# Storing the last tile of a fused attention and feed-forward kernel in three parts

## The diff under test

The sums of the last tile are taken in another order in the last three blocks, so that `acc[0]`, `acc[1]` and `acc[2]` end one after the other, each with a semaphore of its own. Each is copied when it is done (VectorE 0 and 2, ScalarE 1) and stored by a DMA of its own (256 KB in place of one of 768 KB). The semaphore `out_stored` is made outside the phases, and SyncE's wait for the last stores is moved from the end of the first block to behind the branch (and to the start of the general path). The other five tiles are treated as before.

```diff
                 acc=acc, gate=(gate0, gate1), val=(val0, val1), total=total)
 
 
+
+OUT_STORED = 16 * (STEPS2 + KT)
+
+
 def second_phase(nc, ctx, y1, w_gate, w_val, w_down, rms_g, outT, tag, t, consts, up_w, first=None):
 
     def sem(name):
@@ -1161,7 +1165,8 @@
     g_lo_done = sem("g_lo_done")
     down_done = sem("down_done")
     out_dve, out_act = sem("out_dve"), sem("out_act")
-    out_stored = sem("out_stored")
+    out_stored = first["out_stored"] if first else sem("out_stored")
+    last_down, last_out = [[sem(f"last_{n}{k}") for k in range(KT)] for n in ("down", "out")]
     passed = sem("passed")
 
     up_parts = [] if first else [(w_gate, flat(wg_hi), flat(wg_lo)), (w_val, flat(wv_hi), flat(wv_lo))]
@@ -1175,7 +1180,16 @@
         sp.dma_start(y_in[par][:, :, :], y1[:, :, bass.ds(s * GT2, GT2)])\
           .then_inc(y_loaded[par], 16)
 
+    def sp_last(sp, s):
+
+        for k in range(KT):
+            sp.wait_ge(last_out[k], 1)
+            sp.dma_start(outT[s, :, k, :], out_sb[:, k, :]).then_inc(out_stored, 16)
+
     def sp_step(sp, s, prep, par):
+        if not prep:
+            sp_last(sp, s)
+            return
         if not isinstance(s, int):
             sp_load(sp, s + 2, par)
         sp_wait(sp, out_dve, s + 1, passed)
@@ -1236,6 +1250,11 @@
                 act_rms(act, s + 1)
             if prep and i == 8:
                 act_x_hi(act, s + 1, 1 - par)
+        if not prep:
+            act.wait_ge(out_stored, 16 * s + 16)
+            act.wait_ge(last_down[1], 1)
+            nc.scalar.activation(out_sb[:, 1, :], acc[1][:, :], ACT.Copy).then_inc(last_out[1], 1)
+            return
         act.wait_ge(down_done, s + 1)
         act.wait_ge(out_stored, 16 * s + 16)
         for k in (1, 2):
@@ -1255,25 +1274,31 @@
                 dve_norm(dve, s + 1, 1 - par)
             if prep and i == 9:
                 dve_x_lo(dve, s + 1, 1 - par)
+        if not prep:
+            dve.wait_ge(out_stored, 16 * s + 16)
+            dve.wait_ge(last_down[0], 1)
+            nc.vector.tensor_copy(out_sb[:, 0, :], acc[0][:, :]).then_inc(last_out[0], 1)
+            dve.wait_ge(last_down[2], 1)
+            nc.vector.tensor_copy(out_sb[:, 2, :], acc[2][:, :]).then_inc(last_out[2], 1)
+            return
         dve.wait_ge(down_done, s + 1)
         dve.wait_ge(out_stored, 16 * s + 16)
         nc.vector.tensor_copy(out_sb[:, 0, :], acc[0][:, :]).then_inc(out_dve, 1)
 
-    def pe_down(pe, s, i):
-
-
-        pe.wait_ge(g_lo_done, s * NF2 + i + 1)
+    def pe_down(pe, s, i, ks=range(KT), last=None):
+        if 0 in ks:
+            pe.wait_ge(g_lo_done, s * NF2 + i + 1)
         if i % 2 == 0:
             pe.wait_ge(w_cut, n_w_up + i // 2 + 1)
         if first and i == 0:
             pe.wait_ge(y1_copied, KT * STEPS)
-        for k in range(KT):
+        for k in ks:
             for w, x in ((wd_hi, g_hi), (wd_hi, g_lo), (wd_lo, g_hi)):
-                last = nc.tensor.matmul(acc[k][:, :], w[:, i, k * P:(k + 1) * P], x[:, i % LAG, :],
-                                        start=(i == 0 and w is wd_hi and x is g_hi),
-                                        stop=(i == NF2 - 1 and w is wd_lo))
+                mm = nc.tensor.matmul(acc[k][:, :], w[:, i, k * P:(k + 1) * P], x[:, i % LAG, :],
+                                      start=(i == 0 and w is wd_hi and x is g_hi),
+                                      stop=(i == NF2 - 1 and w is wd_lo))
         if i == NF2 - 1:
-            last.then_inc(down_done, 1)
+            mm.then_inc(last or down_done, 1)
 
     def pe_step(pe, s, prep, par):
         pe.wait_ge(x_lo_done, s + 1)
@@ -1294,8 +1319,17 @@
                 last.then_inc(done, 1)
             if prep and i == 4:
                 pe_sum(pe, s + 1)
-        for i in range(NF2 - LAG, NF2):
-            pe_down(pe, s, i)
+        if prep:
+            for i in range(NF2 - LAG, NF2):
+                pe_down(pe, s, i)
+        else:
+
+            pe_down(pe, s, NF2 - 3)
+            pe_down(pe, s, NF2 - 2, (0, 1))
+            pe_down(pe, s, NF2 - 1, (0,), last_down[0])
+            pe_down(pe, s, NF2 - 2, (2,))
+            pe_down(pe, s, NF2 - 1, (1,), last_down[1])
+            pe_down(pe, s, NF2 - 1, (2,), last_down[2])
 
     def pool_step(pool, s, prep, par):
         if prep:
@@ -1339,7 +1373,8 @@
             sp_load(sp, 1, 1)
             load_w(sp)
         run(sp, sp_step)
-        sp.wait_ge(out_stored, 16 * STEPS2 + 16)
+        if not first:
+            sp.wait_ge(out_stored, OUT_STORED)
 
     def gpsimd(pool):
         pool_sum(pool, 0)
@@ -1614,21 +1649,28 @@
     y1 = nc.dram_tensor("y1", [P, KT, B * S], F32).ap()
     flag = nc.dram_tensor("flag", [1, 1], I32).ap()
     own = attention_tensors(nc)
+    ending = ExitStack()
+    out_stored = ending.enter_context(nc.semaphore("s_out_stored"))
     with ExitStack() as ctx:
         up_w = up_weights(nc, ctx, "s")
         consts = second_consts(nc, ctx, "s")
         with ExitStack() as over:
             later = second_tensors(nc, over, "s")
         first = {n: ctx.enter_context(nc.semaphore(f"f_{n}")) for n in ("up_done", "down_done", "y1_copied", "y1_stored")}
+        first["out_stored"] = out_stored
         second = second_phase(nc, ctx, y1, w_gate, w_val, w_down, rms_g, outT, "s", later, consts, up_w, first)
         first_phase(nc, aP, qP, kP, vP, w_in, w_out, y1, flag, own, up_w, w_gate, w_val, first, second)
 
     unsafe = nc.values_load(flag[0:1, 0:1], min_val=0, max_val=1)
     with nc.If(unsafe != 0):
+        nc.sync.wait_ge(out_stored, OUT_STORED)
         att = nc.dram_tensor("att", [B, E, S], F32).ap()
         general_attention(nc, aT, qkT, qkv, att)
         general_first_phase(nc, w_in, w_out, y1, att)
         second_alone(nc, y1, w_gate, w_val, w_down, rms_g, outT, "t")
+
+    nc.sync.wait_ge(out_stored, OUT_STORED)
+    ending.close()
 
 
 def kernel(q, k, v, a_re, a_im, moe_w_in, moe_w_out, moe2_w_gate, moe2_w_val, moe2_w_out, moe2_rms_g):
```

## The computation

```python
def _moe2_ref(x, w_gate, w_val, w_out, rms_g):
    rms = np.sqrt(np.mean(x * x, axis=-1, keepdims=True) + 1e-06)
    xn = x / rms * rms_g
    g = xn @ w_gate                       # 384 -> 1536
    silu = g * (1.0 / (1.0 + np.exp(-g)))
    val = xn @ w_val                      # 384 -> 1536
    return (silu * val @ w_out).astype(np.float32)   # 1536 -> 384
```

## Where the time went without the edit

| what | before |
|---|---|
| median of 3 runs | 1133.48 us (1131.44 to 1136.27) |
| profiled execution: time, span | 1134.46 us, 1132.9 us |
| TensorE (PE) busy | 1008.5 us, 89% |
| VectorE (DVE) busy | 685.9 us, 61% |
| ScalarE (ACT) busy | 514.1 us, 45% |
| mean granted TensorE clock | 0.994 |

### One profiled run, no edit

One profiled execution on the slowest core, in us unless ns is written; L12 is line 12 of the kernel. 1 busy time (PEld: TensorE's weight loads), 2 busy tenths in 40 slices (PEclk: granted clock), 3 DMA queues, 4 the chain that ended last, 5 costly groups with the idle time before them and its releaser, 6 DMA issues.

```text
span 1132.9 us, 14938 instructions
## 1 busy us (share of the span) xinstructions
PE 1008.5 (89%) x5832; PEld 908.2 (80%) x5832; DVE 685.9 (61%) x1207; ACT 514.1 (45%) x816; POOL 34.9 (3%) x34
## 2 busy tenths in 40 slices
PE   0035599999999999999999989999999999999996
PEld 0024599999999999999999988888888888888885
DVE  4988889989898998998634653423324224232221
ACT  5423466575765756655545752323233232222211
POOL 0000000000000000000000006000000000000000
PEclk9999999999999999999999999999999999999998
DMA  5356461724527245371621522010010100000000
GB/s 181 84 153 196 122 185 42 233 89 139 176 71 230 57 141 174 84 203 34 201 60 58 173 73 88 1 56 1 1 56 0 54 1 0 28 1 1 28 1 30
DMA packets 76473, 99.24 MB, mean 88 GB/s; under 512 B 4723, under 2 KB 60019, under 8 KB 75379
## 3 DMA queue, kind: packets, MB, share of 16 engines
q1 hardware_dynamic: 69266, 81.80, 24.2%
q10 hardware_dynamic: 7136, 16.52, 4.2%
HBM read 65.28 MB, written 33.03 MB: 87 GB/s over the span
## 4 chain that ended last, share of the span: by engine, by line
PE 63%; DVE 16%; DMA 8%; ACT 7%; issue 4%; ACTq 1%; SPq 0%; POOL 0%; DVEq 0%
PE s_val L1291 13%; PE s_gate L1291 13%; PE s_acc L1272 13%; PE f_acc L308 9%; PE f_up L299 8%; DMA f_big<-aP 4%; PE f_turn L804 2%; DMA kd<-f_kpk 2%; DVE f_ramp L722 1%; DMA f_qT<-qd 1%; DVE f_prd L563 1%; DVE f_prd L620 1%; DVE f_g_lo L727 1%; PE f_turn L835 1%; PE f_turn L822 1%
## 5 line engine op out<-in xcount | busy, mean ns | idle before, releaser
L1249 DVE TENSOR_TENSOR s_silu<-s_silu,s_val 128x512 f32<-128x512 f32 x72 | 49.5, 687 | 233.7 <-PE s_val L1291 233.7
L308 PE MATMUL f_acc<-f_g_hi,f_wo_hi 128*128 128x384 f32 x384 | 134.0, 349 | 5.3 <-DVE f_g_lo L727 5.3
L299 PE MATMUL f_up<-f_x_hi,f_wi_hi 128*128 128x384 f32 x384 | 132.4, 345 | 7.0 <-DVE f_x_lo L717 7.0
L299 PE MATMUL f_up<-f_x_hi,f_wi_lo 128*128 128x384 f32 x384 | 130.0, 339 | 0.0
L299 PE MATMUL f_up<-f_x_lo,f_wi_hi 128*128 128x384 f32 x384 | 129.8, 338 | 0.0
L308 PE MATMUL f_acc<-f_g_hi,f_wo_lo 128*128 128x384 f32 x384 | 129.1, 336 | 0.0
L308 PE MATMUL f_acc<-f_g_lo,f_wo_hi 128*128 128x384 f32 x384 | 129.1, 336 | 0.0
L1232 ACT ACTIVATE s_g_hi<-s_silu 128x512 fp32r<-128x512 f32 x72 | 45.5, 632 | 159.0 <-DVE s_silu L1249 159.0
L511 ACT ACTIVATE f_g_hi<-f_ramp 128x384 fp32r<-128x384 f32 x128 | 67.0, 523 | 94.3 <-DVE f_ramp L722 80.7
L1230 ACT ACTIVATE s_silu<-s_gate 128x512 f32<-128x512 f32 x72 | 43.0, 597 | 131.4 <-PE s_gate L1291 131.4
L504 ACT ACTIVATE f_ramp<-f_up,f_consts 128x384 f32<-128x384 f32 x128 | 73.4, 573 | 52.3 <-PE f_up L299 48.1
(11 more groups left out here) (120 smaller groups left out, 2118.4 us busy)
## 6 DMA issues: line engine op xcount, KB each, us to landing
qd<-f_qpk SPq DMA_DIRECT2D x24, 384.0 KB, 3.5
kd<-f_kpk SPq DMA_DIRECT2D x24, 384.0 KB, 4.0
f_kT<-kd SPq DMA_DIRECT2D x24, 384.0 KB, 3.6
f_qT<-qd SPq DMA_DIRECT2D x24, 384.0 KB, 4.4
f_big<-aP ACTq DMA_DIRECT2D x6, 1152.0 KB, 8.7
f_kk<-kP SPq DMA_DIRECT2D x8, 576.0 KB, 5.4
f_qraw<-qP SPq DMA_DIRECT2D x24, 192.0 KB, 3.8
f_v<-vP SPq DMA_DIRECT2D x24, 192.0 KB, 4.7
```

The lines of the kernel that those rows point to most:

```text
L299: last = nc.tensor.matmul(dst, w[:, i, k, :], xs[:, k, :], start=(k == 0 and w is wi[0] and xs is x[0]), stop=(k == KT - 1 and w is wi[1]))
L308: last = nc.tensor.matmul(acc[k][:, :], w[:, i, k * P:(k + 1) * P], g[:, t % LAG, :], start=(i == 0 and w is wo[0] and g is g_hi), stop=(i ...
L1249: nc.vector.tensor_tensor(silu[:, i % LAG, :], silu[:, i % LAG, :], ps_val[i % 2][:, :], ALU.mult)\
```

## Forecast, written ahead of the run

It took the serial tail behind the last matmul, with TensorE idle, as all the change touches: 3.5 us saved up to the drain, less a few tenths, net 3.3 us; predicted 1130.2 us, between 1127.7 and 1132.8 us.

## Measured

Change in run time: -0.24%.

| | before | after |
|---|---|---|
| median of 22 runs each | 1133.32 us (1128.62 to 1136.27) | 1130.10 us (1127.10 to 1136.08) |
| ratio after / before | | 0.9976, 95% interval 0.9966 to 0.9986 |
| profiled execution: time, span | 1134.46 us, 1132.9 us | 1132.15 us, 1130.6 us |
| mean granted TensorE clock | 0.994 | 0.982 |

The change takes 3.2 us off the median, 0.28%. The ratio in the table is not formed from the two medians and says 0.24% (0.14 to 0.34%, or 1.6 to 3.9 us); its interval does not reach 1. Both granted clocks are ordinary ones: timed runs of either kernel show 0.98 to 1.00, and in this profile the clock is lower in the first phase alone, far ahead of the changed code.

A forecast was written before the change was run, and what follows sets the result against it.

The forecast's parts named there:

- The sum: Tail behind the last matmul: 3.5 us off up to the drain, a few tenths set against it, net 3.3 us less.
- The end of TensorE does not move: Matmul phases: the matmuls stay the same in number, so TensorE should end at the same time as before.
- The shorter last copy, 0.4 us: Behind the last matmul: one VectorE copy of 0.69 us replaces ScalarE's two copies of 1.09 us, saving 0.4 us.
- SyncE's end-of-block drain near 1.1 us behind the last matmul: End of first block: third store issued near 1123.6 us, taking 0.34 us; drain near 1123.9 us in place of 1127.4 us.
- Drain to end, 5.5 us and a few tenths for sharing: Ending: drain to end costs 5.5 us; a few tenths more for added waits, issues and DMA engines shared with the stores.
- The last store is hidden: Behind the branch: the last store, 3.3 us from issue to wait's end, lands at about 1127 us, before the ending needs it.
- The strongest way to the other side: Ending: drain or flag load waits until stores land, longer ending costs another 0.5 us, giving 1134.0 us; no chance of its own.

## Afterwards

### Why the prediction was right

The main cause of the gain is that the wait for the last store no longer stands in the open. Before, SyncE waited 2.8 us for it ahead of the block's end, with every other engine idle; after, it waits 0.5 us behind the branch, while TensorE's own branch of 4.2 us is running and sets the end. With the wait moved alone, all else as before, the stretch from the last matmul to the end fell from 10.1 to 7.6 us; with the whole change it fell to 6.7 us. The medians of those kernels, 1130.46 and 1130.10 us against 1133.66 and 1133.32 us for the kernel before, agree with this.

- **The sum.** The prediction took 3.5 us off the stretch up to the drain, set a few tenths against it and forecast 3.3 us less in all, 1130.2 us. The stretch up to the drain lost 3.2 us (4.6 to 1.4), the whole tail (last matmul to end) 3.4 us, the median 3.2 us (1133.32 to 1130.10). That forecast and median lie within 0.1 us of each other is luck in part: two errors, 0.3 us in the drain and 0.4 us the other way in the ending (below), nearly cancel, and the interval of the timed runs is 1.6 to 3.9 us less.
- **The end of TensorE does not move.** Right: from the first store of the second phase to the end of the last matmul it took 371.8 us before and after.
- **The shorter last copy, 0.4 us.** Right: with only the three copies and one store of 768 KB, the issue came 0.4 us sooner and the tail was 9.6 us in place of 10.1.
- **SyncE's end-of-block drain near 1.1 us behind the last matmul.** 0.3 us short: it came at 1.4 us. The issue took 0.40 us in place of 0.34, and the prediction left out the 0.3 us that stand between the end of the last issue and the drain.
- **Drain to end, 5.5 us and a few tenths for sharing.** It took 5.2 us. The prediction took the 4.3 us behind the assertion as one piece. It is TensorE's branch, which took 4.4 us before and 4.2 us after. In the kernels with no store under way at the branch it took 4.1 to 4.4 us, so a difference of that size is scatter. The sharing is real, but costs nothing here, since the last part has landed before the branch's instructions are fetched: with a single store of 768 KB under way at the branch, it took 4.8 us; with 3 MB more to store, 7.9 us.
- **The last store is hidden.** Right: SyncE passed the moved wait at 1127.1 us, 3.5 us before the end. With 1 MB more to store it still passed 2.2 us before the end.
- **The strongest way to the other side**, a drain or flag load that waits for the stores, 1134.0 us. It did not happen: the drain took 7 ns and the flag load 0.69 us with stores under way, also with 3 MB more. (There both came 1.9 us later, behind longer DMA issues on SyncE.)

Two things the prediction did not say. The parts of the change overlap: the moved wait alone is worth 2.5 us of tail, the three parts alone 1.7 us, together 3.4 us and not 4.2, since a store whose wait is hidden no longer brings the drain forward by landing sooner. Beside the moved wait, the three parts bring 1.0 us: 0.4 by the earlier issue and 0.6 by a branch of 4.2 in place of 4.8 us. The traces show where the 0.6 us comes from: the 16 KB packet with instructions, behind which TensorE's branch ends, begins 0.9 us after the branch with the three parts and 1.6 us after it with one store of 768 KB still under way as the branch begins. And the new order of the sums brings nothing: without it the tail was 6.7 us as well.

The medians can't carry this split; it rests on one profile of each kernel. With the moved wait alone the time was 1130.46 us, with the three parts alone 1130.29 us, both within the scatter of the whole change's 1130.10 us, so by the times alone either half would pass for the whole. For the three parts alone the medians show 3.4 us less than before, with an interval that begins at 2.0, while their tail shows 1.7; where the rest lies is open.

### What to carry to other kernels

When an ending is a series of waits, with nothing else running, look for a step that doesn't need what is waited for, and put the wait behind it; then the transfer's time counts only as far as it outlasts that step. Look also at what the step itself loads: a branch whose instructions are still to come is lengthened by a large store in front of it (4.8 us in place of 4.2 here). Cutting the last transfer into parts is worth most where its landing is waited for in the open (1.7 us of tail here, 1.0 us beside the moved wait). What is left of this tail is mostly the branch: 4.2 of 6.7 us. Where the total scatters more than the change can bring, measure from a fixed event near it to the end, as here from the last matmul.

### What the runs showed of the hardware

- The branch over the general path took TensorE 4.1 to 4.4 us with no store under way, the other engines 0.05 to 0.07 us, though all skip the same lines of the kernel; why they differ is not shown. In all eight kernels TensorE's branch ended 1.4 to 1.6 us after a 16 KB packet with instructions had landed. In seven of them it sets the end.
- Stores under way lengthen it, as that packet then begins later: 4.8 us with 768 KB just issued, 7.9 us with 3 MB more.
- The issue of a tile's store on SyncE took 0.33 to 0.37 us with nothing large just ahead of it, and the third of three 256 KB stores 0.40 to 0.50 us. Behind 1 MB more the second part's issue still took 0.34 us and the third's 1.2; behind 3 MB more they took 1.5 and 1.2 us. The engine that issues is held up, and with it all that stands behind the issue.
